# Half-width stationary operands for the products with the imaginary weights

## What was changed

The spectrum's negated half is no longer written. At the start VectorE writes the negatives of the imaginary weights (`less_hi`, `less_lo`). In S3 each matmul of 128 stationary columns with an imaginary weight becomes two of 64 columns: the imaginary part times the negative weight goes to output partitions 0 to 63, the real part times the weight to partitions 64 to 127. The semaphore `e2n` and its wait are gone, and the layout of `xt` is packed without the extra 64 columns.

```diff
@@ -215,6 +215,7 @@
         fwd_sb = sb("fwd_sb", P, K2, P)
         wr_hi, wr_lo = sb("wr_hi", P, KH, D, dt=F16), sb("wr_lo", P, KH, D, dt=F16)
         wi_hi, wi_lo = sb("wi_hi", P, KH, D, dt=F16), sb("wi_lo", P, KH, D, dt=F16)
+        less_hi, less_lo = sb("less_hi", P, KH, D, dt=F16), sb("less_lo", P, KH, D, dt=F16)
         mix_top, mix_all, mix_binade, mix_rec, mix_k, mix_scale = (sb(n, P, w) for n, w in (
             ("mix_top", 2), ("mix_all", 1), ("mix_binade", 1), ("mix_rec", 1), ("mix_k", 1), ("mix_scale", 1)))
         x_sum, x_size = sb("x_sum", P, B * S1N), sb("x_size", P, 2 * D)
@@ -242,7 +243,7 @@
         x_in = [xw[0:ROWS, i] for i in range(4)]
         s1_out = [s1w[0:ROWS, i, :] for i in range(4)]
         z_in, inv_in = several("z_in", 4, P, D), several("inv_in", 4, P, P)
-        xt = several("xt", 2, P, 2, KH, 192, dt=F16)
+        xt = several("xt", 2, P, 2, KH, 2, P // 2, dt=F16)
         neg = sb("neg", P, D)
         ythr, s4_out = several("ythr", 2, P, D), several("s4_out", 2, P, D)
         zp_in = several("zp_in", 2, ROWS, TP, D)
@@ -269,7 +270,7 @@
         s_sto = [sem(f"s_sto{i}") for i in range(2)]
         x_dve, x_act, x_tot, k_x = (sem(n) for n in ("x_dve", "x_act", "x_tot", "k_x"))
         mix_max, mix_sum, k_mix, mix_hi, mix_lo = (sem(n) for n in ("mix_max", "mix_sum", "k_mix", "mix_hi", "mix_lo"))
-        e2l, e2n = sem("e2l"), sem("e2n")
+        e2l = sem("e2l")
         p1, p2, p3, p4, p5 = (sem(f"p{i}") for i in range(1, 6))
         e1, e2, e4, e5, e5l = sem("e1"), sem("e2"), sem("e4"), sem("e5"), sem("e5l")
         m_neg, m_thr, m_prime, m_bias = sem("m_neg"), sem("m_thr"), sem("m_prime"), sem("m_bias")
@@ -485,14 +486,15 @@
                 pe.wait_ge(m_bias, c + 1)
                 pe.wait_ge(e2l, c + 1)
                 for h in range(KH):
-                    add(upper[:, h, 64:192], wr_hi[:, h, :])
-                    add(upper[:, h, 64:192], wr_lo[:, h, :])
-                    add(lower[:, h, 64:192], wr_hi[:, h, :])
-                pe.wait_ge(e2n, c + 1)
+                    add(upper[:, h, :, :].rearrange("p i m -> p (i m)"), wr_hi[:, h, :])
+                    add(upper[:, h, :, :].rearrange("p i m -> p (i m)"), wr_lo[:, h, :])
+                    add(lower[:, h, :, :].rearrange("p i m -> p (i m)"), wr_hi[:, h, :])
                 for h in range(KH):
-                    add(upper[:, h, 0:128], wi_hi[:, h, :])
-                    add(upper[:, h, 0:128], wi_lo[:, h, :])
-                    mm = add(lower[:, h, 0:128], wi_hi[:, h, :])
+                    for part, less, more in ((upper, less_hi, wi_hi), (upper, less_lo, wi_lo), (lower, less_hi, wi_hi)):
+                        pe.matmul(bank[0:P // 2, 0:D], part[:, h, 1, :], less[:, h, :],
+                                  start=False, stop=False, skip_group_check=True)
+                        mm = pe.matmul(bank[P // 2:P, 0:D], part[:, h, 0, :], more[:, h, :],
+                                       start=False, stop=False, skip_group_check=True)
                 mm.then_inc(p3, 1)
 
             def step_s4(c, bank):
@@ -623,7 +625,7 @@
                     step_s2(u, h_ps[0][:, u % 2, :])
                 if 1 <= u <= PRE:
                     if u == 1:
-                        pe.wait_ge(mix_lo, 2)
+                        pe.wait_ge(mix_lo, 4)
                     step_s3(u - 1, h_ps[1][:, (u - 1) % 2, :])
                 if u >= 2:
                     if u >= 4:
@@ -732,7 +734,7 @@
                     act.wait_ge(p3, c - 1)
                 both = bank[:, 0:KH * P].rearrange("p (h m) -> p h m", h=KH)
                 act.wait_ge(k_x, X_STEPS * (c // K2 + 1))
-                act.activation(xt[c % 2][:, 0, :, 64:192], both, ACT.Identity,
+                act.activation(xt[c % 2][:, 0].rearrange("p h i m -> p h (i m)"), both, ACT.Identity,
                                scale=x_scale[:, c // K2:c // K2 + 1]).then_inc(e2, 1)
 
             def sum_abs(g):
@@ -966,10 +968,10 @@
             def lower_x(c, bank):
                 both = bank[:, 0:KH * P].rearrange("p (h m) -> p h m", h=KH)
                 dve.wait_ge(e2, c + 1)
-                dve.scalar_tensor_tensor(out=xt[c % 2][:, 1, :, 64:192], in0=both, scalar=x_scale[:, c // K2:c // K2 + 1],
-                                         in1=xt[c % 2][:, 0, :, 64:192], op0=ALU.mult, op1=ALU.subtract).then_inc(e2l, 1)
-                dve.wait_ge(e2l, c + 1)
-                dve.tensor_scalar(xt[c % 2][:, :, :, 0:64], xt[c % 2][:, :, :, 128:192], -1.0, None, ALU.mult).then_inc(e2n, 1)
+                dve.scalar_tensor_tensor(out=xt[c % 2][:, 1].rearrange("p h i m -> p h (i m)"), in0=both,
+                                         scalar=x_scale[:, c // K2:c // K2 + 1],
+                                         in1=xt[c % 2][:, 0].rearrange("p h i m -> p h (i m)"),
+                                         op0=ALU.mult, op1=ALU.subtract).then_inc(e2l, 1)
 
             def evacuate_s1(g, bank):
                 i = s1_place(g)
@@ -1060,6 +1062,9 @@
                 dve.wait_ge(mix_hi, i + 1)
                 dve.scalar_tensor_tensor(out=part_lo[:, :, :], in0=mix_stage(i), scalar=mix_scale[:, 0:1],
                                          in1=part_hi[:, :, :], op0=ALU.mult, op1=ALU.subtract).then_inc(mix_lo, 1)
+            dve.tensor_scalar(less_hi[:, :, :], wi_hi[:, :, :], -1.0, None, ALU.mult).then_inc(mix_lo, 1)
+            dve.wait_ge(mix_lo, 2)
+            dve.tensor_scalar(less_lo[:, :, :], wi_lo[:, :, :], -1.0, None, ALU.mult).then_inc(mix_lo, 1)
             lower_x(0, h_ps[0][:, 0, :])
             for u in range(1, PRE + 1):
                 if u < PRE:
```

## The computation

```python
X = np.fft.rfft(x, axis=1)
Xr, Xi = (X.real.astype(np.float32), X.imag.astype(np.float32))
Yr = Xr @ w_r - Xi @ w_i + b_r
Yi = Xr @ w_i + Xi @ w_r + b_i
lam = 0.01
Yr = np.sign(Yr) * np.maximum(np.abs(Yr) - lam, 0.0)
Yi = np.sign(Yi) * np.maximum(np.abs(Yi) - lam, 0.0)
Y = Yr.astype(np.float64) + 1j * Yi.astype(np.float64)
y = np.fft.irfft(Y, n=x.shape[1], axis=1)
...
h = x @ w_in
h2 = h * h
h3 = h2 * h
P = a[0] + a[1] * h + a[2] * h2 + a[3] * h3
Q = 1.0 + np.abs(b[0]) * np.abs(h) + np.abs(b[1]) * h2
g = P / (Q + 1e-06)
return (g @ w_out).astype(np.float32)
```

## Where the time went without the edit

| | before |
|---|---|
| time, median of 3 (lowest to highest) | 1415.33 us (1413.79 to 1416.25) |
| span of the profiled execution | 1411.3 us |
| TensorE matmul busy | 1368.9 us (97%), 7406 matmuls |
| TensorE weight load busy | 962.8 us (68%) |
| VectorE busy | 1325.1 us (94%) |
| ScalarE busy | 1207.4 us (86%) |
| GpSimd busy | 632.0 us (45%) |
| mean granted TensorE clock | 0.997 |

### One profiled run, no edit

The page is one execution under the profiler, slowest core; times in us unless marked ns, Lnnn a source line. Parts: engine busy times, 40 slices in busy tenths (PEclk is TensorE's granted clock), DMA queues, the critical chain, the costliest instruction groups (busy, mean ns, idle before and its releaser), DMA issues.

```text
span 1411.3 us, 21573 instructions
## 1 busy us (share of the span) xinstructions
PE 1368.9 (97%) x7406; PEld 962.8 (68%) x7406; DVE 1325.1 (94%) x1624; ACT 1207.4 (86%) x1750; POOL 632.0 (45%) x417
## 2 busy tenths in 40 slices
PE   7998999999999999999999999999999999999987
PEld 3775776777767676777776776777766666666666
DVE  4676999999999999999999999999999999999998
ACT  4687998998888989988988988888888888998875
POOL 0001444444544445445445454454545555555554
PEclk9999999999999999999999999999999999999999
DMA  8986666666556656655465555565455545555443
GB/s 273 280 251 142 153 149 140 147 148 139 115 140 147 138 132 132 142 117 125 105 133 113 129 115 127 112 137 116 96 115 113 110 90 117 110 121 108 86 95 72
DMA packets 97850, 188.07 MB, mean 133 GB/s; under 512 B 11152, under 2 KB 57680, under 8 KB 97744
## 3 DMA queue, kind: packets, MB, share of 16 engines
q0 software_dynamic: 29952, 98.58, 37.8%
q1 hardware_dynamic: 67792, 88.12, 21.0%
HBM read 50.60 MB, written 37.49 MB: 62 GB/s over the span
## 4 chain that ended last, share of the span: by engine, by line
PE 66%; DVE 22%; issue 6%; DMA 3%; ACT 2%; POOL 0%; SPq 0%; ACTq 0%; POOLq 0%
PE h_ps L568 23%; PE o_ps L598 8%; PE o_ps L583 8%; PE o_ps L585 8%; PE d L483 6%; DVE den L1103 5%; DVE num L1109 5%; DVE g_hi L1098 5%; DVE num L1123 5%; PE d L545 3%; PE d L501 2%; PE d L476 2%; PE d L470 2%; DMA spec<-s_out 1%; PE h_ps L483 1%
## 5 line engine op out<-in xcount | busy, mean ns | idle before, releaser
L1187 POOL TENSOR_TENSOR g_lo<-num,sq 128x940 fp32r<-128x940 f32 (+1 forms) x205 | 467.2, 2279 | 93.9 <-DVE num L1109 93.1
L1179 POOL DMA_DIRECT2D den<-sq x208 | 182.6, 878 | 672.8 <-ACT sq L819 446.2
L583 PE MATMUL o_ps<-g_hi,wout_hi 128*128 128x470 f32 (+1 forms) x832 | 341.1, 411 | 2.2 <-DVE g_hi L1098 2.2
L585 PE MATMUL o_ps<-g_hi,wout_lo 128*128 128x470 f32 (+1 forms) x832 | 309.3, 373 | 0.0
L568 PE MATMUL h_ps<-yt_hi,win_hi 128*128 128x470 f16 (+1 forms) x832 | 300.8, 361 | 3.9 <-DVE num L1126 3.9
L568 PE MATMUL h_ps<-yt_lo,win_hi 128*128 128x470 f16 (+1 forms) x832 | 298.7, 359 | 0.0
L568 PE MATMUL h_ps<-yt_hi,win_lo 128*128 128x470 f16 (+1 forms) x832 | 298.7, 359 | 0.0
L1123 DVE TENSOR_TENSOR num<-h_ps,num 128x940 f32<-128x940 f32 (+1 forms) x208 | 231.9, 1115 | 24.3 <-ACT num L822 23.4
L1126 DVE SCALAR_TENSOR_TENSOR num<-num,coef,h_ps 128x940 f32<-128x940 f32 (+1 forms) x208 | 245.1, 1179 | 7.4
L1103 DVE SCALAR_TENSOR_TENSOR den<-den,g_hi 128x940 f32<-128x940 f32 (+1 forms) x208 | 245.3, 1180 | 0.2
L1098 DVE SCALAR_TENSOR_TENSOR g_hi<-num,a_sb,sq 128x940 fp32r<-128x940 f32 (+1 forms) x208 | 244.2, 1174 | 0.0
(11 more groups left out here) (147 smaller groups left out, 1525.2 us busy)
## 6 DMA issues: line engine op xcount, KB each, us to landing
den<-sq POOLq DMA_DIRECT2D x200, 470.0 KB, 4.4
z_in<-spec SPq DMA_DIRECT2D x96, 128.0 KB, 3.0
spec<-s_out SPq DMA_DIRECT2D x96, 128.0 KB, 2.8
xw<-in_x SPq DMA_DIRECT2D x31, 384.0 KB, 4.9
out_t<-o_sb SPq DMA_DIRECT2D x25, 470.0 KB, 5.0
spec<-s1w SPq DMA_DIRECT2D x56, 192.0 KB, 3.3
zp_in<-spec SPq DMA_DIRECT2D x22, 480.0 KB, 5.0
inv_in<-in_inv SPq DMA_DIRECT2D x96, 64.0 KB, 2.3
```

The source lines that it names most:

```text
L583: pe.matmul(o_ps[:, h, 0:w], wout_hi[:, f, h * P:(h + 1) * P], g_hi[q % 3][:, j, 0:w], start=f == 0, stop=False)
L585: mm = pe.matmul(o_ps[:, h, 0:w], wout_lo[:, f, h * P:(h + 1) * P], g_hi[q % 3][:, j, 0:w], start=False, stop=False)
L1187: pool.tensor_tensor(g_lo[r % 2][:, :, 0:cols(r)], ring(num, r), ring(sq, r), ALU.mult).then_inc(n_g, 1)
```

## A guess before measuring

TensorE was taken to bound the stretch with the steps, VectorE closely behind. 1415 us plus 19 us for width changes and doubled loads, less 3 us from VectorE, under 1 us at the start, gave 1432 us, range 1411 to 1474 us.

## Timing with the edit

Run time went up by 1.5%.

| | before | changed |
|---|---|---|
| time, median (lowest to highest) | 1415.25 us (1413.79 to 1416.25, 4 runs) | 1436.45 us (1436.42 to 1436.76, 4 runs) |
| span of the profiled execution | 1411.3 us | 1434.6 us |
| TensorE matmul busy, count | 1368.9 us, 7406 | 1397.4 us, 7982 |
| VectorE busy | 1325.1 us | 1312.9 us |

The changed kernel is slower by 21.2 us. The ratio is 1.0152, with a 95% interval from 1.0139 to 1.0166. The granted TensorE clock was 0.998 on average, as before (0.997), so the clock has no part in it.

The account below looks back on a forecast made before the run.

Parts of the forecast that it names:

- TensorE sets the pace where the steps lie among the feed-forward slots, VectorE closely behind: Between 340 and 900 us TensorE, listed busy 558.47 of 560 us, sets the pace; VectorE is listed busy 542.85 us.
- At most 3 us from the negation taken off VectorE: Over 96 steps of S3, VectorE loses 22 us of negation work, of which at most 3 us shortens the path.
- Two narrow matmuls that write different output halves run at once: In S3, two neighbouring half-width matmuls with different output halves overlap and cost what one full-width matmul did, adding nothing.
- the upper bound: If S3's narrow matmuls run one after the other, each step gains 0.66 us, 96 steps 63 us, ending about 1472 us.
- Something is lost where the width changes, 0.2 us a step, 19 us: On TensorE in S3, width changes and doubled loads together cost a guessed 0.2 us a step, 19 us in all.
- Loads that double cost something too: In S3, doubled weight loads lose something, counted within the same guess of 0.2 us a step, 19 us.
- The two added negations at the start take under 1 us: At the kernel's start, two added negations of 512 columns cost under 1 us.
- The strongest way to the other side: Pairs overlap fully, the width change is free and VectorE's shorter work is passed on: about 1408 us; faster by over 0.2%: 0.22.

## Review

### Why the prediction was right, and where its size came from

The change made the kernel slower by 21.2 us (1436.45 against 1415.25 us), and the cause is TensorE's changes between stationary operands 128 and 64 columns wide, two in each of the 96 steps. With one narrow pair a step in place of six the kernel took 1436.1 us, with twelve pairs 1437.1 us, and with four changes of width a step, with the same matmuls, 1454.2 us. So the price hangs on the number of changes and not on the number of narrow matmuls. The layout of the spectrum's buffer has no part in it: with the layout and the negation of the kernel before, and the pairs alone, it took 1437.6 us.

The forecast was 1432 us, built of these steps (1415 + 19 - 3, and under 1 us at the start):

- TensorE sets the pace where the steps lie among the feed-forward slots, VectorE closely behind. This held. With the negation left out of the kernel before altogether, and its minus sign with it, the kernel took 1412.5 us beside 1414.95 us of the kernel before, 2.4 us less for 22 us of VectorE's work; VectorE waited longer for ScalarE instead (15.1 us against 9.0 us ahead of one operation between 340 and 900 us).
- At most 3 us from the negation taken off VectorE. This held by the medians: 2.4 us alone (interval 1.6 to 4.1 us), and 1.2 us, less than the intervals resolve, beside narrow pairs (1437.6 us with the negation kept, 1436.45 us without).
- Two narrow matmuls that write different output halves run at once. This held, and was an expectation without a row behind it. In the trace the two start together and pairs follow 0.11 us apart, like full-width matmuls. With all twelve narrow matmuls of a step written to one output half, so that the other half lacks its products, the kernel took 1495.5 us, 59.1 us more, close to the 63 us that the forecast gave as the upper bound. The forecast put the end for that case at 1472 us; its own terms give 1415 + 63 - 3 = 1475 us, so that its range, up to 1474 us, stopped just short of its upper bound.
- Something is lost where the width changes, 0.2 us a step, 19 us. The mechanism held; the size was a guess with no row behind it, a third of the upper bound, and that it came out near is luck. On TensorE the two changes cost 0.31 us a step (1.84 us against 1.53 us from the first matmul of a step to the second one behind it), half as much again as the guess. Between the feed-forward slots 0.28 us a step reaches the measured time, 18.8 us for 67 steps. In the first 29 steps only 0.10 us does, 3.0 us, where 0.31 us a step would be 9 us: TensorE waits for VectorE there at times, and these waits shrank from 5.1 to 1.8 us in all, about half of the difference. Where the other half was made up isn't shown.
- Loads that double cost something too. This was wrong in kind: twelve pairs, with 24 loads a step, took 1437.1 us, and six pairs, with 18 loads, 1436.45 us, a difference below what the intervals resolve.
- The two added negations at the start take under 1 us. This held: the first step's products came 0.3 us later.
- The strongest way to the other side, 1408 us, needed both a free change of width and 7 us from VectorE. Neither was there: the negation left out altogether brought 2.4 us. It also lay below the forecast's own range, which began at 1411 us.

The Trainium skill, TensorEngine Tiling (Array Packing), Key Properties, says that tiles run in parallel and that a change of tiling mode drains TensorE. On the first the trace agrees: starts together within a pair. On the second it shows the loss, 0.20 us from start to start across a change where 0.11 us is usual, but not an array that ran empty: the first pair is listed as starting at 438.62 us and the last full-width matmul in front of it as running from 438.42 to 438.69 us, and the ends of matmuls are modelled.

What the time at a change is spent on is not shown by a run of its own. The sizes speak for the weight load that is not made ahead. Into the narrow pairs and out of them to float16 matmuls the change costs about 0.10 us, and a float16 load is listed with 0.10 to 0.11 us; out of them to float32 matmuls, of the feed-forward layer and of S5 alike, it costs 0.19 us, and such a load is listed with 0.19 us. The first load behind a change is listed with its matmul, while within a width a load is listed 0.1 to 0.2 us ahead of its own. That the array must run empty first stays a rival: it would have to explain why leaving costs twice as much when float32 matmuls follow.

No version beat the kernel before by a useful amount. Leaving the negation out brought 2.4 us, so a mere shift of it to another engine can't be expected to bring more, and on GpSimd it brought nothing (1414.7 us): it took 1727 ns a time where VectorE had needed 226, and two of VectorE's own operations grew by 65 ns each.

### What to carry to other kernels

Two half-width stationary operands with different output halves ran at once here at the price of one full-width matmul (float16, 256 moving columns, 0.11 us), but each time that TensorE went from full width to half width or back about 0.1 us was lost, 0.19 us where float32 matmuls followed, whether one pair or twelve stood in between. Keep the widths of neighbouring matmuls equal, or gather the narrow ones into few long runs, above all where TensorE is already the engine that sets the pace. Ask what a relief of a second, slightly less busy engine is worth by leaving its work out once: here 22 us of work were worth 2.4 us.

### What the hardware showed beyond that

- TensorE started matmuls out of program order where their output half was free. With six matmuls for one half written ahead of six for the other, the seventh started 0.01 us behind the third and ahead of the fourth, in each of the 96 steps, and the kernel cost 19.9 us more than with alternating halves instead of the 59.1 us of no overlap.
- Two of VectorE's operations of 940 columns went from 1208 to 1273 ns and from 1188 to 1253 ns when GpSimd did the negation. That the two engines disturbed each other is the likely reading, but no run measured it by itself. For the second operation the comparison is clean: without any negation it took 1188 ns too. The first took 1234 ns without any negation, which leaves 39 of its 65 ns for GpSimd.
